# Router products of both expert layers in two 64-column halves of the array

## What was changed

Each of the router's four products becomes two, one for tokens 0 to 63 and one for tokens 64 to 127. A half has 64 stationary columns in place of 128 and writes 64 partitions of the same bank; the moving operand is the same for both. The two halves of a channel block follow each other before the next channel block. `P` is 128, `D` is 64, `KD` is 4.

```diff
             def router(bank, turned, cols):
                 for k in range(KD):
-                    mm = pe.matmul(ps[:, bank, 0:cols.stop - cols.start], turned[:, k * P:(k + 1) * P],
-                                   gates_sb[:, k, cols], start=(k == 0), stop=(k == KD - 1))
+                    for rows in (slice(0, D), slice(D, P)):
+                        mm = pe.matmul(ps[rows, bank, 0:cols.stop - cols.start],
+                                       turned[:, k * P + rows.start:k * P + rows.stop],
+                                       gates_sb[:, k, cols], start=(k == 0), stop=(k == KD - 1))
                 return mm
```

## The computation

```python
x = attention(q, k, v).reshape(3072, 512)

# layer 1
logits = x @ w_gate + modality_bias[modality_id]          # w_gate: 512 x 8
e_idx, gate = argmax(logits), max(softmax(logits))
for e in range(8):
    m = e_idx == e
    y[m] = gate[m] * (relu(x[m] @ w1[e]) @ w2[e])         # w1: 512 x 1024, w2: 1024 x 512

# layer 2: the same, with two products for the router and no bias
logits, eom = y @ w_gate2, sigmoid(y @ w_output_gate2)    # each 512 x 8
out[m] = gate[m] * eom[m, e] * (relu(y[m] @ w1b[e]) @ w2b[e])
```

## Baseline

| | before |
|---|---|
| time, median of 3 runs | 928.69 us |
| profiled execution: time / span | 923.88 us / 922.1 us |
| PE (TensorE products) busy | 868.9 us (94%), 5217 records |
| PEld (TensorE weight loads) busy | 722.1 us (78%) |
| POOL / DVE / ACT busy | 472.7 / 333.2 / 314.5 us |
| router products of layer 1 (L449, from xT) | 192 records, 255 ns mean, 19.7 to 146.5 us |
| router products of layer 2 (L449, from yT) | 208 records, 256 ns mean, 184.3 to 516.8 us |
| PE idle on DVE's at_sb (attention) | 6.6 us in 2 waits |

### One profiled run, no edit

One profiled execution on the slowest core, in us unless ns is written; L12 is line 12 of the kernel. 1 busy time (PEld: TensorE's weight loads), 2 busy tenths in 40 slices (PEclk: granted clock), 3 DMA queues, 4 the chain that ended last, 5 costly groups with the idle time before them and its releaser, 6 DMA issues. The chain is left out here.

```text
span 922.1 us, 18748 instructions
## 1 busy us (share of the span) xinstructions
PE 868.9 (94%) x5217; PEld 722.1 (78%) x5218; DVE 333.2 (36%) x543; ACT 314.5 (34%) x558; POOL 472.7 (51%) x464
## 2 busy tenths in 40 slices
PE   8999979899999999999998768999999999999993
PEld 4899967688888888888887447888888888888872
DVE  3888865730000250000014782353400483343400
ACT  1222225243343343343344103333433433443340
POOL 5355535454444554444446344566555566656542
PEclk9999988999999999999999769999999999999996
DMA  8889854551111152101104234244411463433100
GB/s 294 272 255 268 226 194 104 177 177 46 28 41 37 47 152 88 34 34 46 31 23 132 70 89 145 67 149 159 132 45 38 120 207 122 136 118 109 62 11 22
DMA packets 34459, 103.96 MB, mean 113 GB/s; under 512 B 10378, under 2 KB 10538, under 8 KB 31872
## 3 DMA queue, kind: packets, MB, share of 16 engines
q1 hardware_dynamic: 17136, 71.47, 25.9%
q0 software_dynamic: 10096, 25.71, 8.3%
q10 hardware_dynamic: 7200, 6.41, 2.0%
HBM read 87.39 MB, written 20.89 MB: 117 GB/s over the span
## 5 line engine op out<-in xcount | busy, mean ns | idle before, releaser
L577 PE MATMUL ps<-w_all,h_hi 128*128 (+1 forms) x864 | 276.4, 401 | 6.9 <-POOL h_lo L927 6.3
L553 PE MATMUL ps<-w_all,x_hi 128*128 (+1 forms) x864 | 244.0, 404 | 2.3 <-issue 1.3
L1351 DVE CAST w_all<-stage 128x1024 f32 (+1 forms) x80 | 74.7, 934 | 472.5 <-PE ps L553 395.0
L577 PEld LDWEIGHTS ps<-w_all,h_hi 128*128 128x128 f32 x864 | 159.6, 190 | 41.3 <-issue 7.8
L553 PEld LDWEIGHTS ps<-w_all,x_hi 128*128 128x128 f32 x864 | 160.6, 191 | 37.2 <-issue 3.3
L577 PE MATMUL ps<-w_all,h_lo 128*128 (+1 forms) x432 | 171.0, 396 | 0.0
L920 POOL TENSOR_TENSOR x_lo<-x_full,x_hi 128x512 fp32r<-128x512 f32 x57 | 77.6, 1361 | 150.7 <-ACT x_full L732 150.6
L927 POOL TENSOR_TENSOR h_lo<-h_full,h_hi 128x512 fp32r<-128x512 f32 x108 | 140.0, 1320 | 28.7 <-ACT h_hi L744 28.0
L553 PE MATMUL ps<-w_all,x_lo 128*128 (+1 forms) x432 | 136.8, 397 | 1.4 <-POOL x_lo L920 1.4
L1353 DVE TENSOR_TENSOR w_all<-stage,w_all 128x1024 f32 (+1 forms) x80 | 119.8, 1498 | 10.6
L736 ACT ACTIVATE h_sb<-ps 128x1024 f32<-128x1024 f32 x54 | 55.4, 1026 | 172.1 <-PE ps L553 172.1
(11 more groups left out here) (214 smaller groups left out, 882.8 us busy)
## 6 DMA issues: line engine op xcount, KB each, us to landing
stage<-weights SPq DMA_DIRECT2D x88, 512.0 KB, 4.1
qkv_sb<-qkv SPq DMA_DIRECT2D x20, 1024.0 KB, 7.6
x_rows<-x_sb ACTq DMA_DIRECT2D x24, 256.0 KB, 6.1
qkv_sb<-qkv SPq DMA_DIRECT2D x4, 768.0 KB, 6.1
decay_sb<-decay SPq DMA_DIRECT2D x1, 774.0 KB, 8.9
xg<-y_rows,gather_idx POOLq DMA_INDIRECT x31, 3.5
xg<-x_rows,gather_idx POOLq DMA_INDIRECT x29, 3.4
out<-y_sb,scatter_idx POOLq DMA_INDIRECT x28, 2.8
```

Source lines behind the costliest of these rows:

```text
L553: mm = pe.matmul(ps[:, H_BANK + n], x[:, k * P:(k + 1) * P], w[:, cols_at(off, k * FF + n * 512)], start=(k == 0 and first), stop=(k == KD ...
L577: mm = pe.matmul(ps[:, O_BANK], h[:, f * P:(f + 1) * P], w[:, cols_at(off, KD * FF + f * DM)], start=(f == 0 and first), stop=(f == KF - 1 ...
L1351: v.tensor_copy(w_hi[:, cols], raw).then_inc(whi_ready, 1)
```

## On the chip

Slower: a run takes 3.1% more time than it did.

The kernel became slower: 956.62 us (median of 4 runs, 953.33 to 958.36) against 929.21 us before (median of 4), a ratio of 1.031 with a 95% interval of 1.028 to 1.034.

What follows compares the result with a forecast made beforehand. The prediction took TensorE to set the pace where the change acts. Layer 2's router calls give 2.9 us and the attention's about 2 us, together 5 us less: 923.5 us, in a range from 917.5 to 929.0 us.

Steps and rivals of the forecast that it cites:

- PE was busy throughout: TensorE sets the pace in the attention and layer 1's steps; router savings reach the end, fully in layer 1, partly in attention.
- 16 half-width records pass faster than 8 whole ones: In each router call, 16 half-width records take 0.56 us as in the state update, against 0.81 us now, saving 0.25 us.
- a switch into half width costs 0.10 to 0.19 us: Each router call gets one more switch into halves, where the array has to drain, costing 0.10 to 0.19 us.
- 0.11 us a call is left: After the switch's cost, each router call still saves 0.06 to 0.15 us, about 0.11; layer 2's 26 calls give 2.9 us.
- the attention gives about 2 us of it: The attention's 24 router calls could give 2.6 us, counted as about 2 us because DMA and DVE are busy there too.
- The way to a slower kernel that was named: Both call ends drain and doubled instructions outweigh shorter loads: 0.1 us lost in 50 calls, 934 us; slower by over 0.5%: 0.08.

## Review

### Why the prediction was wrong

It forecast 923.5 us, about 5 us less (928.69 less 5 is 923.7); the kernel takes 956.62 us. The main cause: layer 2's router is the last work ahead of the branch that closes the loop over layer 1's blocks. The change puts 32 loads and products there in place of 16, and they take less time than the long products that they push out of TensorE's queue; and the switch into half width held the sequencer until the array made it. It so comes to the branch as the router starts, and not 2.2 us ahead of it, and its 2.6 us from the branch through the transposes of the hidden values, an If and two table loads to the next first product are no longer covered. The array idles for 1.13 us more in each step; a step takes 14.95 us in place of 13.75. Over 23 steps that is 27.4 us; the loop's exit adds 2.6 us.

What shows it: with the router call moved 12 products ahead of the branch and half width kept, the stall was gone and the kernel took 926.64 us; with one of the two table loads left out, 938.96 us; and with whole-width products and those loads made twice, 957.63 us. Twice as many whole-width products brought the branch from 2.2 to 0.3 us ahead of the router's first record, so the count does most of it. The rest, to 0.1 us behind that record, came with half width alone; by an estimate from the traces it makes 0.56 of the 1.13 us. In the attention of the kernel before, too, the sequencer got past half-width products behind whole-width ones only 0.02 us after they had started, and past half-width products behind half-width ones 0.20 us before. Half width in the attention's router alone took 924.36 us against 927.25: no loss there, where no branch or table load stands behind the calls.

- **That PE was busy throughout, so that time saved in a router call reaches the end.** This is the step that failed. It took an array without idle time for one that only its own work bounds. The records of the array don't show how far ahead the sequencer was; the branch and load lines do, and there the kernel before had about 0.15 us to spare: with the table loads made twice, the sequencer took 1.30 us more and the array idled 1.14 us more. The Trainium skill, "Perfetto Trace Analysis", section "Sequencer Loop", says that the sequencer pushes engine instructions into a queue and starts executing control instructions in its own microcode. The trace agrees: the branch back was taken 2.2 us before the router's first record started.
- **That 16 half-width records pass faster than 8 whole ones, about 0.57 us against 0.81.** Right: the call in the attention takes 0.57 us (63.03 to 63.60).
- **That a switch into half width costs 0.10 to 0.19 us.** Right for the array, at its low end, and without the price that the sequencer pays for it: in layer 1's steps the router started 0.33 us after the start of the last product, where 0.22 had been usual (306.48 to 306.81; 307.87 to 308.09). The Trainium skill, "TensorEngine Tiling (Array Packing)", section "Key Properties", says that changing the tiling mode drains TensorE; this 0.11 us agrees with it.
- **That 0.11 us a call is left.** Right where nothing waits behind the call: with the router moved, steps take 13.68 us with half width and 13.79 with whole width. In an attention tile the span from the first transpose to the product behind the router fell from 1.30 to 1.16 us.
- **That the attention gives about 2 us of it.** Not settled: with half width there alone, the ratio was 0.998, with an interval of 0.9945 to 1.0008.
- **The way to a slower kernel that was named,** drains at both ends of a call and the doubled instructions, 934 us: the side was right, but the drain cost the array only 0.11 us. The doubled instructions cost by their place ahead of the branch and not by their own time, which was the mechanism that was missing.

### What to carry to other kernels

In a loop on the chip, look at what stands right ahead of the branch, and read on the branch and load lines of the engine how far its sequencer is ahead there; an array that is never idle may have little to spare, here about 0.15 us a step. Put long instructions, not many short ones and no switch of width, between such a spot and the branch, or take register work out of the stretch behind it. Here, the split of the router was worth 0.11 us a step as soon as it stood 12 long products ahead of the branch, and cost 1.20 us a step when it stood right ahead of it.

### What the runs showed of the hardware

With a whole-width router right ahead of the loop's branch, TensorE's sequencer was there ahead of the array by a fixed count of records, weight loads and products together: 33 were still to start in the kernel before and with twice the whole-width products, though these were worth 3.0 and about 2.0 us of time up to the transposes. That the count is a limit of the queue is the reading that fits both; the limit itself was not measured. With half-width products in the attention it was 34 (a state update behind the values).

A switch from whole to half width held the sequencer: its first instruction behind such a call came 0.02 us after the call's first product had started, in all full steps of the change, with the router in the middle of the second product as well, and in the attention of the kernel before. Behind a half-width call that follows another one it came 0.20 us before the call started.

The Trainium skill, "TensorE: Matmul & The Clock Gate", gives 64 as TensorE's queue depth in its opening table; at this branch no run here shows the sequencer that far ahead.

A table load by the sequencer is 0.30 us in its own record, but about 0.75 us pass from one load's start to the next one's (307.80 to 308.55), with the register work and the range assertion between. From the branch to the first product the sequencer took 2.6 us with nothing in its way.
